# A dense second product computed transposed, with router and row copies fed from it

### What does this kernel compute?

```python
def _moe_ref(x, w_in, w_out):                # w_in 512 x 2048, w_out 2048 x 512
    h = x @ w_in
    g = np.maximum(h, 0.0) + np.log1p(np.exp(-np.abs(h)))
    return (g @ w_out).astype(np.float32)

def _moe2_ref(x, w_gate, w_noise, noise, w1, w2):   # 8 experts, 512 -> 1024 -> 512
    logits = x @ w_gate
    noise_scale = np.log1p(np.exp(x @ w_noise))
    noisy_logits = logits + noise_scale * noise
    top2 = np.argpartition(-noisy_logits, 2, axis=1)[:, :2]
    ...
    for e in range(E):
        for k in range(2):
            mask = top2[:, k] == e
            h = np.maximum(x[mask] @ w1[e], 0.0)
            out[mask] += top2_w[mask, k, None] * (h @ w2[e])
    return out
```

### What was edited?

The second dense product takes the weights as its stationary operand and 384 tokens as the moving one, so that a group's result stands transposed in four banks; ScalarE copies it to `x2T` (now in the part of `xT` that the first group has used up), one bank at a time. The router reads `x2T`. TensorE turns `x2T` back into rows for the scatter, and they are copied into `x2` by VectorE, or for the last group by ScalarE. Eleven VectorE instructions that make constants of the table stand within the first group, no longer ahead of it; a clearing of `zeros` is gone. ScalarE reads the addresses of the first two expert tiles before it waits for the scatters.

```diff
@@ -169,7 +170,7 @@
         with ExitStack() as tmp:
             y_sb = sb("y_sb", [P, DM], FP32, tmp)
         zeros = sb("zeros", [P, XW], FP32)
-        x2T = zeros[:, 0:DM].rearrange("p (k n) -> p k n", k=KD)
+        x2T = xT[:, 0:GN, :].rearrange("p t k -> p (t k)").rearrange("p (k n) -> p k n", k=KD)
         tok = sb("tok", [P, NTILE + 1], I32)
         gate_tab = sb("gate_tab", [P, NTILE + 1, NE], FP32)
         late_tok = sb("late_tok", [P, LATE, XW - DM], I32)
@@ -213,9 +214,10 @@
         colT_ps = [banks[:, 1536:2560].rearrange("p (a n) -> p a n", a=2)[:, :, 0:HALF], ps5, banks[:, 1536:2048]]
         o_ps = ps6[:, 0:QT * VW].rearrange("p (t d) -> p t d", d=VW)
         maxT_ps, xT_ps = ps7, ps7
-        acc = [ps01[:, 0:512], ps01[:, 512:1024], ps23[:, 0:512]]
-        h_ps = [ps23[:, 512:512 + GN], ps4[:, 0:GN]]
-        x2T_ps, logits, rank = ps5, ps6[:, 0:GT * 2 * NE], ps7
+        acc = [banks[:, 512 * d:512 * d + GN] for d in range(KD)]
+        h_ps = [ps4[:, 0:GN], ps5[:, 0:GN]]
+        rows_ps = [ps6, ps4, ps5]
+        logits, rank = ps7[:, 0:GT * 2 * NE], ps7[:, GT * 2 * NE:]
         eh_ps, ehT_ps, exT_ps, ey_ps = ps01, ps23, ps4, ps5
@@ -482,6 +485,7 @@
                 pool.wait_ge(s_routed, g + 1)
                 pool.wait_ge(s_ids, g + 1)
+                pool.wait_ge(s_x2, GT * (g + 1))
                 for j in range(GT):
                     for e in range(2):
                         pool.indirect_dma_start(
@@ -634,16 +638,20 @@
                 act.wait_ge(s_diff, g + 1)
                 act.activation(r_s[:, 1, :], r_s[:, 0, :], ACT.Exp).then_inc(s_ratio, 1)
-            def take_x2(g):
-                act.wait_ge(s_down, FC * (g + 1))
-                wait(act, s_scat, g * (2 * GT * 16))
-                for j in range(GT):
-                    act.activation(x2[:, j, 0:DM], acc[j], ACT.Copy).then_inc(s_x2, 1)
+            def take_x2T(g):
+                wait(act, s_turned, g * GT)
+                for d in range(KD):
+                    act.wait_ge(s_down, g * DOWNS + (FC + d))
+                    act.activation(x2T[:, d, :], acc[d], ACT.Copy).then_inc(s_x2T, 1)
+
+            def take_rows(g, j):
+                act.wait_ge(s_turned, GT * g + j + 1)
+                act.activation(x2[:, j, 0:DM], rows_ps[j], ACT.Copy).then_inc(s_x2, 1)
             def group(g, routes):
                 if routes:
                     split_x(g)
-                    take_x2(g - 1)
+                    take_x2T(g - 1)
                 for f in range(FC):
                     softplus(g, f)
                     if routes and f == 5:
@@ -654,13 +662,20 @@
             group(0, False)
             with act.Fori(1, GROUPS) as g:
                 group(g, True)
-            take_x2(GROUPS - 1)
+            take_x2T(GROUPS - 1)
             noise_scale(GROUPS - 1)
+            act.wait_ge(s_scat, (GROUPS - 1) * (2 * GT * 16))
+            for j in range(GT):
+                take_rows(GROUPS - 1, j)
             gate_ratio(GROUPS - 1)
-            def load_tile(t):
-                row = act.value_load(table[0:1, ds(t + T_ROW, 1)], min_val=0, max_val=NE * CAP)
+            def row_of(t):
+                return act.value_load(table[0:1, ds(t + T_ROW, 1)], min_val=0, max_val=NE * CAP)
+
+            def load_tile(t, row=None):
+                if row is None:
+                    row = row_of(t)
                 wait(act, s_xs, t * 16)
                 wait(act, s_exT, t)
                 act.dma_start(xs[:, :], x_sorted[ds(row, P), 0:DM]).then_inc(s_xs, 16)
@@ -692,13 +707,14 @@
             act.wait_ge(s_table, 1)
             for e in range(NE // 2, NE):
                 pad(act, e)
+            act.wait_ge(s_table, 3)
+            first_row, second_row = row_of(0), row_of(1)
             act.wait_ge(s_scat, 16 * 2 * NTILE)
             act.wait_ge(s_pad, 16 * NE)
-            act.wait_ge(s_table, 3)
+            load_tile(0, first_row)
             bulk = act.value_load(table[0:1, T_BULK:T_BULK + 1], min_val=MINT - LATE, max_val=YT - LATE)
-            load_tile(0)
             split_xs(0)
-            load_tile(1)
+            load_tile(1, second_row)
             relu(0, 0)
             relu(0, 1)
             split_xs(1)
@@ -824,7 +840,7 @@
                 dve.scalar_tensor_tensor(out=g_sb[:, :], in0=h_ps[f % 2], scalar=0.0, in1=h_abs[:, :],
                                          op0=ALU.max, op1=ALU.add).then_inc(s_g, 1)
-                wait(dve, s_down, n - (RING - 1) if f >= RING else g * FC)
+                wait(dve, s_down, g * DOWNS + max(f - RING + 1, 0))
                 dve.wait_ge(s_g, n + 1)
                 dve.tensor_copy(g_hi[:, f % RING, :], g_sb[:, :]).then_inc(s_g_hi, 1)
                 dve.wait_ge(s_g_hi, n + 1)
@@ -833,13 +849,13 @@
             def mark_tokens(g):
-                dve.wait_ge(s_x2, GT * g + 1)
+                wait(dve, s_scat, g * (2 * GT * 16))
                 dve.tensor_copy(x2[:, :, DM:XW].bitcast(I32),
                                 tok[:, ds(g * GT, GT)][:, :, None].to_broadcast([P, GT, XW - DM])).then_inc(s_ids, 1)
-            def take_x2T(g, j):
-                dve.wait_ge(s_x2T, GT * g + (j + 1))
-                dve.tensor_copy(x2T[:, :, :].rearrange("p k n -> p (k n)"), x2T_ps[:, :]).then_inc(s_x2T_sb, 1)
+            def take_rows(g, j):
+                dve.wait_ge(s_turned, GT * g + (j + 1))
+                dve.tensor_copy(x2[:, j, 0:DM], rows_ps[0]).then_inc(s_x2, 1)
             def route_step(done):
@@ -906,15 +922,39 @@
                 step(dve.tensor_tensor(gate_tab[:, ds(g * GT, GT), :], r_pr[:, :, 0, :], r_pr[:, :, 1, :], ALU.add))
                 dve.sem_inc(s_gates, 1)
+            n = [0]
+
+            def step(ins):
+                n[0] += 1
+                ins.then_inc(s_tab, 1)
+                dve.wait_ge(s_tab, n[0])
+
+            count, tiles, ends, shift = (t_nt[:, n_, :] for n_ in range(4))
+
+            def count_up():
+                for c in range(3):
+                    step(dve.tensor_scalar(t_i18[:, c * 8:c * 8 + 8], iota_e[:, :], float(8 * c), None, ALU.add))
+                for c in range(MAXT // 8):
+                    step(dve.tensor_scalar(t_i[:, c * 8:c * 8 + 8], iota_e[0:1, :], float(8 * c), None, ALU.add))
+
+            def bounds():
+                step(dve.tensor_scalar(shift, iota_e[:, :], float(CAP), None, ALU.mult))
+                step(dve.tensor_tensor(t_tri[:, :, :], iota_e[:, :, None].to_broadcast([P, NE, NE]),
+                                       iota_e[:, None, :].to_broadcast([P, NE, NE]), ALU.is_ge))
+
             def group(g, routes):
                 if routes:
                     split_x(g)
                 for f in range(FC):
                     softplus(g, f)
+                    if not routes and f == 5:
+                        count_up()
+                    if not routes and f == 10:
+                        bounds()
                     if routes and f == 1:
                         mark_tokens(g - 1)
-                    if routes and f in (1, 2, 3):
-                        take_x2T(g - 1, f - 1)
+                    if routes and f in (3, 4, 5):
+                        take_rows(g - 1, f - 3)
                     if routes and f == 6:
                         choose(g - 1)
                     if routes and f == 9:
@@ -925,32 +965,12 @@
             dve.wait_ge(s_yzero, 16 * (ZEROED + 1))
             dve.wait_ge(s_const, 13)
             dve.tensor_copy(zeros[:, DM:XW].bitcast(I32), tok[:, NTILE:NTILE + 1].to_broadcast([P, XW - DM])).then_inc(s_zero, 1)
-            n = [0]
-
-            def step(ins):
-                n[0] += 1
-                ins.then_inc(s_tab, 1)
-                dve.wait_ge(s_tab, n[0])
-
-            count, tiles, ends, shift = (t_nt[:, n_, :] for n_ in range(4))
-
-            for c in range(3):
-                step(dve.tensor_scalar(t_i18[:, c * 8:c * 8 + 8], iota_e[:, :], float(8 * c), None, ALU.add))
-            for c in range(MAXT // 8):
-                step(dve.tensor_scalar(t_i[:, c * 8:c * 8 + 8], iota_e[0:1, :], float(8 * c), None, ALU.add))
-            step(dve.tensor_scalar(shift, iota_e[:, :], float(CAP), None, ALU.mult))
-            step(dve.tensor_tensor(t_tri[:, :, :], iota_e[:, :, None].to_broadcast([P, NE, NE]),
-                                   iota_e[:, None, :].to_broadcast([P, NE, NE]), ALU.is_ge))
-
             group(0, False)
             with dve.Fori(1, GROUPS) as g:
                 group(g, True)
+            choose(GROUPS - 1)
             mark_tokens(GROUPS - 1)
-            for j in range(GT):
-                take_x2T(GROUPS - 1, j)
-            choose(GROUPS - 1)
-            step(dve.memset(zeros[:, 0:DM], 0.0))
             place(GROUPS - 1)
@@ -1187,26 +1207,30 @@
                 if isinstance(g, int):
                     pe.wait_ge(s_w, CPW + f + 1)
                 if f == 0:
-                    wait(pe, s_x2, g * GT)
-                c = slice(f * CH, (f + 1) * CH)
```

(51 more changed lines are left out.)

### Where does the old version spend its time?

One profiled execution on the slowest core, in us unless ns is written; L12 is line 12 of the kernel. 1 busy time (PEld: TensorE's weight loads), 2 busy tenths in 40 slices (PEclk: granted clock), 3 DMA queues, 4 the chain that ended last, 5 costly groups with the idle time before them and its releaser, 6 DMA issues.

```text
span 1255.8 us, 21346 instructions
## 1 busy us (share of the span) xinstructions
PE 1192.1 (95%) x6587; PEld 1042.8 (83%) x6588; DVE 501.9 (40%) x1102; ACT 450.7 (36%) x820; POOL 498.1 (40%) x498
## 2 busy tenths in 40 slices
PE   5999999989999999999998379999999999999996
PEld 4999999979999989899997258888888888888884
DVE  7566666664444444544556321111111111114510
ACT  4455555533534334343432012222222222222221
POOL 7355445381001010101168759459997000007221
PEclk9899999989999999999999589999999999999998
DMA  6555544230001010100034355148321111118854
GB/s 158 153 147 152 159 115 114 68 134 1 1 1 51 0 51 0 51 0 34 34 117 163 139 171 175 48 170 317 117 101 42 42 42 42 42 44 275 292 105 73
DMA packets 85875, 123.67 MB, mean 98 GB/s; under 512 B 33856, under 2 KB 33856, under 8 KB 85824
## 3 DMA queue, kind: packets, MB, share of 16 engines
q1 hardware_dynamic: 66064, 79.14, 20.0%
q0 software_dynamic: 7520, 21.58, 6.1%
q10 hardware_dynamic: 12240, 22.30, 5.5%
HBM read 88.21 MB, written 34.77 MB: 98 GB/s over the span
## 4 chain that ended last, share of the span: by engine, by line
PE 87%; DMA 5%; DVE 3%; issue 2%; POOL 1%; ACT 0%; ACTq 0%; SPq 0%; DVEq 0%; POOLq 0%
PE ps L1121 7%; PE ps L1272 5%; PE ps L1274 5%; PE ps L1273 5%; PE ps L1179 5%; PE ps L1297 5%; PE ps L1298 5%; PE ps L1296 5%; PE ps L1181 5%; PE ps L1180 5%; PE ps L1195 5%; PE ps L1196 5%; PE ps L1194 5%; DMA out<-y_back,late_tok 4%; PE ps L1085 4%; PE ps L1282 2%
## 5 line engine op out<-in xcount | busy, mean ns | idle before, releaser
L469 POOL TENSOR_TENSOR W<-raw,W 128x512 fp32r<-128x512 f32 x160 | 208.1, 1301 | 13.3
L999 DVE TENSOR_TENSOR hT_lo<-ps,hT_hi 128x512 fp32r<-128x512 f32 x82 | 52.8, 686 | 290.2 <-ACT hT_hi L682 290.2
L487 POOL DMA_INDIRECT x_sorted<-x,rows_of x36 | 36.1, 1004 | 297.3 <-DVE rows_of L888 285.6
L467 POOL TENSOR_SCALAR W<-raw 128x512 fp32r<-128x512 f32 x160 | 101.4, 634 | 96.5 <-DMA raw<-w_all 95.0
L1179 PE MATMUL ps<-x_hi,W 128*128 128x384 f32 x384 | 133.2, 347 | 3.2 <-DVE g_sb L824 3.2
L1272 PE MATMUL ps<-W,xs_hi 128*128 x328 | 132.8, 405 | 3.3 <-DVE xs_lo L993 3.3
L1296 PE MATMUL ps<-W,hT_hi 128*128 x328 | 130.6, 398 | 2.1 <-DVE hT_lo L999 2.1
L620 ACT ACTIVATE h_abs<-ps 128x384 f32<-128x384 f32 x96 | 47.2, 492 | 234.5 <-PE ps L1181 221.1
L1298 PE MATMUL ps<-W,hT_lo 128*128 x328 | 130.7, 398 | 0.0
L1297 PE MATMUL ps<-W,hT_hi 128*128 x328 | 130.6, 398 | 0.0
L1181 PE MATMUL ps<-x_hi,W 128*128 128x384 f32 x384 | 130.5, 340 | 0.0
(11 more groups left out here) (185 smaller groups left out, 2305.4 us busy)
## 6 DMA issues: line engine op xcount, KB each, us to landing
raw<-w_all SPq DMA_DIRECT2D x80, 512.0 KB, 6.2
xs<-x_sorted ACTq DMA_DIRECT2D x41, 256.0 KB, 2.7
y_packed<-y_sb ACTq DMA_DIRECT2D x40, 256.0 KB, 2.1
q_raw<-qT SPq DMA_DIRECT2D x64, 144.0 KB, 3.0
k_raw<-kT SPq DMA_DIRECT2D x64, 144.0 KB, 3.0
y_packed<-zeros SPq DMA_DIRECT2D x19, 256.0 KB, 3.6
out<-y_high SPq DMA_DIRECT2D x18, 256.0 KB, 4.8
v_sb<-v SPq DMA_DIRECT2D x32, 128.0 KB, 2.2
```

Of the source, the lines that this page charges most:

```text
L469: pool.tensor_tensor(W[:, buf, 1, at], raw[buf][c // 2][:, c % 2, :], hi.bitcast(FP32), ALU.subtract).then_inc(s_w, 1)
```

### What were the times without the change?

| | before |
|---|---|
| median of 3 runs | 1254.3 us (1252.23 to 1255.74) |
| the profiled execution's own time | 1257.55 us |
| its span | 1255.8 us |
| mean granted TensorE clock | 0.974 |
| TensorE matmul busy | 1192.1 us (95%) |
| VectorE, ScalarE, GpSimd busy | 501.9, 450.7, 498.1 us |
| TensorE, 560 to 640 us (dense stage) | 80.00 of 80.00 us busy, clock 1.00 |
| TensorE, 700 to 740 us (between the stages) | 14.09 of 40.00 us busy, clock 0.62 |

### Faster or slower?

The edit hardly moved the run time (-0.48%).

The changed kernel takes 1248.18 us (1246.21 to 1250.87, 6 runs) against 1253.69 us before (1252.23 to 1257.27, 6 runs): a ratio of 0.9952 with an interval of 0.9934 to 0.9971, so about 0.5% faster. The forecast was 1249.5 us.

What follows compares the result with a forecast made beforehand. The prediction took TensorE to bound the dense and expert stages and GpSimd to cap the gain between them: 4.3 + 0.5 = 4.8 us net of the dense loss, so 1254.3 - 4.8 = 1249.5 us, range 1246.5 to 1253.5 us.

Steps and rivals of the forecast that it cites:

- The router's results, the logits, come 6.8 us earlier: Behind the last dense group: about 0.5 us of copy, then 3.1 us of router rounds, so logits some 6.8 us earlier.
- caps the gain through the start of its scatter: Behind the last group: GpSimd's 5.70 us wait lets the scatter start 5.7 us earlier at most, near 4.3 us net.
- the turning fits beside the choice of experts: Behind the last group: turning the transposed result back into rows fits beside the choice of experts; no cost given.
- The dense stage loses 1.9 us, by 0.02 us a chunk: Dense stage: second product priced at the first's 2.10 us against 2.08 us, 96 chunks, about 1.9 us lost.
- Reading the first row address early is worth 0.5 us: Before the first expert tile: a 0.28 us address read leaves the path, taken as 0.5 us with the issue gap.
- The expert stage moves as a whole: Expert stage: again bound by TensorE, it shifts as a whole; no gain or loss of its own given.
- The way to be slower: Dense stage: the new second product's 1152 matmuls 10 ns further apart cost 11.5 us, giving 1261.0 us; chance of slower 0.07.

### Why was the prediction right, and where its terms were not?

The forecast was 1249.5 us, with 1246.5 to 1253.5 us, and faster as the likeliest outcome. The measured 1248.18 us lies in it. The main cause of the gain is the shorter way from the last dense matmul to the first expert tile: it fell from 34.8 to 30.0 us in the traces. With a serial order like the old one put back there alone (each tile of the last group turned into rows, copied and only then multiplied by the router's weights, one after the other) the kernel took 1252.6 us, against 1253.6 us for the kernel before beside it and 1248.2 us for the changed one. In the traces the 4.8 us are 3.6 us of earlier landing, 1.1 us of address reads that left the path and 0.1 us behind the load. The sum came out, but several terms were off and made up for each other, so that its closeness is in part luck.

- **The router's results, the logits, come 6.8 us earlier.** Measured 6.5 us: they are taken 3.44 us after the last dense matmul, not 9.95 us. The copies of the transposed result to `x2T` run beside the last chunk, with one of 0.5 us left over, and the 24 router matmuls take 2.85 us in one go, where three rounds of transposing, copying and routing were a chain of handovers. This step was right, though its own sum gives less: 0.5 us of copy and 3.1 us of router rounds from 9.95 us leave 6.35 us. About 2.0 us of the 6.5 us come by the clock: the same 24 matmuls took 1.06 + 1.89 + 1.89 = 4.84 us before, where the granted clock fell to 0.50 from 697 to 703 us, and they now end while it is 1.00.
- **GpSimd, which splits weights into high and low parts, caps the gain through the start of its scatter, at 5.7 us, so that the two stages net 4.3 us.** The size was near: the writes start 3.65 us earlier behind the last group, and the dense stage gave 1.0 us in this pair of traces, 4.65 us together. How 5.7 us became 4.3 us was not worked out, and 5.7 less the dense loss of 1.9 would be 3.8 us, so this is luck. The mechanism was wrong. With the last scatter one split pair later in GpSimd's order it started 2.1 us later and its data landed no later (24.4 against 24.5 us after the last dense matmul). The landing follows the first of the eight pads (writes of zeros behind the experts' rows, which VectorE's counts release), by 12.4 to 12.7 us in seven kernels, as the scatters and the pads, 3.7 MB, fill the DMA engines together; with 1.03 MB more it was 15.3 us, though there the last pads were also issued 2.3 us later after the first. I had looked at the scatters alone and left out the writes that share the DMA engines with them and that the load waits for too.
- **What took 6.5 us down to 3.65 us.** The missing 2.9 us have two parts, of 1.8 and 1.1 us. First, GpSimd still splits weights while VectorE routes; before, it had been done by then. With GpSimd idle in that stretch the pads started 1.8 us sooner (the time of that kernel, 1247.3 us, isn't told apart from 1248.2 us), and the VectorE instructions fell from 1.30, 0.94 and 1.13 us to 0.18, 0.21 and 0.16 us. The Trainium skill has a rule on this in "SBUF — State Buffer", section "Who interferes with whom": VectorE and GpSimd share a pair of ports, which a VectorE instruction in a two-port mode takes, and whichever begins first holds it for the whole instruction; a VectorE instruction with two inputs in SBUF contends with a GpSimd instruction that reads SBUF. The trace agrees: the long instruction at 693.36 us ended at 694.66, beside a GpSimd subtraction from 693.35 to 694.62. The first two of the three have two inputs in SBUF; in which mode the third, a cast, ran stands in no trace. Second, the ranks wait on TensorE behind the three turns into rows: with GpSimd idle, from the logits to the numbered rows still took 5.66 us against 4.58 us before, with a 1.56 us wait of VectorE for the ranks (the matmuls that number the rows). I had written that the turning fits beside the choice of experts; it does not quite, since each turn waits for the copy of the one before, and since the second and third took 1.1 us where the first took 0.64 us, at a granted clock of 0.50.
- **The dense stage loses 1.9 us, by 0.02 us a chunk.** It lost nothing that shows: it went from 430.4 to 429.4 us. The 1.0 us is no proof of a gain either, since the kernel before with only the early constants and addresses took 429.7 us there, and six kernels with the new product 429.2 to 430.1 us. The second product came out at 2.08 us a chunk, as in its old form, and the first product went from 2.10 to 2.08 us. I had taken the first product's 2.10 us as the price of its shape, but the same shape runs at 2.08 us now. What makes the last 0.02 us was not isolated. From the first to the last chunk the stage has three differences. Ordinary chunks are 0.03 us shorter. In the chunks where the routing of the group before is woven in there are about 0.4 us more per group, because no transposes fill TensorE's wait for the softplus there any longer, so that the five woven groups, shorter chunks and all, together take about 1.3 us more. And near the end one chunk is 1.4 us shorter by the clock, as told in the last section.
- **Reading the first row address early is worth 0.5 us.** It is worth 1.07 us: the time from the last landing to the load's issue went from 1.23 to 0.16 us, and to 0.15 us in the kernel before with only the small parts of the change. I had counted one read of 0.28 us; a second read of 0.28 us, of a loop count, and the issue time round both lay on the path as well.
- **The expert stage moves as a whole.** Right: from its first matmul to the end it takes 527.9 us before and 528.5 us after.
- **The way to be slower**, 10 ns more per matmul of the new second product, did not come: its steps are 0.17 us, as in the first product.

### What carries over to other kernels?

A short serial stretch between two stages that are full is worth more than a few nanoseconds per matmul in either of them: look there for results that are transposed, copied and waited for in turn, and let the producing matmul write the layout that the next one reads. When such a stretch gets shorter, ask what ran to its end just ahead of it and now runs beside it, and which transfers the next stage waits for besides the one in the chain: add up all their bytes. An interval in the profile that stays the same while the starts inside it are moved about shows the limit better than the name of what came last.

### What did the runs show of the hardware that was not expected?

- The DMA engines were busy at 80% or more for about 9 us with eight pads and six scatters under way, at 369 GB/s in the mean. More bytes moved the end in proportion: 1.03 MB more, 2.8 us more.
- TensorE's granted clock fell in the kernel before within the dense stage, after an idle time of 2.89 us, and did not in the changed kernel after 2.83 us. The first matmul behind the idle time (in brackets), before and after:

```profile
669.79 0.69 PE L1179 MATMUL ps<-x_hi,W 128*128 128x384 f32 x1 [2.89 <-DVE g_sb L824]
```

```profile
665.90 0.44 PE L1199 MATMUL ps<-x_hi,W 128*128 128x384 f32 x1 [2.83 <-DVE g_sb L840]
```

  The windows of both (columns: stretch, its length, busy time of TensorE matmul and weight load, VectorE, ScalarE and GpSimd with their counts; then granted clock, DMA share, GB/s), first of before:

```profile
670.00:674.00 4.00, 4.00 (x15) 3.90 (x16) 2.23 (x5) 1.82 (x4) 2.27 (x3) 0.65 0.63 244
```

```profile
666.00:670.00 4.00, 4.00 (x23) 4.00 (x24) 2.41 (x6) 3.03 (x6) 2.39 (x3) 1.00 0.57 219
```

  The chunk behind it took 3.71 us before and 2.35 us after. The kernel before with only the small parts of the change had the drop as well (3.45 us, after 2.92 us idle); the five other kernels with the new product did not (2.35 to 2.37 us, after 2.76 to 3.00 us idle). So the length of the idle time alone doesn't tell the two kinds apart. A clock of 0.5 is the lower of the two levels, 1.2 GHz; the 0.65 is a mean over both. Why the kernels with the new product escape it isn't shown.
- The same short VectorE instruction takes 0.16 or 1.13 us, by where it falls against GpSimd's subtractions (the cast of the row counts: 0.16 us before and with GpSimd idle, 1.13 us in the changed kernel).
- In the same stretch between the stages TensorE's work of one kind took nearly twice as long once the granted clock was 0.50: 8 router matmuls 1.89 us instead of 1.06 us, the four transposes that turn one tile into rows 1.1 us instead of 0.64 us.
